# Another way to the inverse magnitude of the decays: ScalarE's approximate inverse root with one step of third order

### What is the reference?

```python
mag = np.sqrt(a_re * a_re + a_im * a_im)
scale = np.minimum(mag, 0.999) / (mag + 1e-06)
a_re_n, a_im_n = a_re * scale, a_im * scale
for t in range(S):                       # 768 steps, 4 batches, 8 heads of 48
    S_re, S_im = ar * S_re - ai * S_im + kv, ar * S_im + ai * S_re
    y[:, :, t] = q[:, :, t] @ S_re
x = y, tokens by heads                   # 3072 x 384
x = sum over 4 experts of p[:, e] * (relu(x @ w1[e]) @ w2[e])
h = x @ w_in;  out = np.maximum(0.01 * h, h) @ w_out
```

### What was edited?

ACT now computes `Abs_reciprocal_sqrt` of the squared magnitude in place of `Sqrt`. A polynomial in n_s * n_i^2, written as a square plus a constant, refines it: ACT squares, DVE multiplies, ACT squares with scale and bias, DVE adds and multiplies. The two reciprocals and the operations around them on DVE are gone. The magnitude, n_s * n_i, is now a product on DVE; POOL's `magnitude` and its slot are gone. The factor mag / (mag + 1e-6) comes from ACT alone: a square with bias, a second `Abs_reciprocal_sqrt`, and `Copy` with scale and bias. Per norm DVE has 7 instructions where it had 11, ACT 8 where it had 6. The steps have other slots.

```diff
-ACT_AT = {0: ["k1"], 1: ["n1"], 2: ["x3", "n2"], 4: ["k2", "x4"], 5: ["k3", "x5", "n3"], 6: ["x6", "n4"], 7: ["k4"],
+ACT_AT = {0: ["k1"], 1: ["n1"], 2: ["x3"], 3: ["n2"], 4: ["k2", "x4"], 5: ["k3", "x5", "n3"], 6: ["x6"], 7: ["k4", "n4"],
...
-DVE_AT = {0: ["q1"], 1: ["k1", "m1"], 2: ["+n1"], 3: ["q2", "m2", "+n2"],
-          4: ["k2", "q3", "+n3"], 5: ["m3", "k3", "q4", "+n4"], 6: ["m4", "+n5"],
-          7: ["k4", "q5", "m5", "+n6"], 8: ["k5", "q6", "+n7", "+u0", "+u1"], 9: ["m6", "+u2", "+u3", "+u4", "+u5"],
+DVE_AT = {0: ["q1"], 1: ["k1", "m1"], 2: ["+n1"], 3: ["q2", "m2"],
+          4: ["k2", "q3", "+n2"], 5: ["m3", "k3", "q4"], 6: ["m4", "+n3"],
+          7: ["k4", "q5", "m5"], 8: ["k5", "q6", "+n4", "+u0", "+u1"], 9: ["m6", "+u2", "+u3", "+u4", "+u5"],
...
-POOL_AT = {5: ["+d"], 7: ["+g"], 9: ["+t"]}
+POOL_AT = {5: ["+d"], 9: ["+t"]}
...
-TINY = 1e-18
+TINY = 2.0 ** -42
...
+ROOT_A = 0.375 ** 0.5
+ROOT_B = -ROOT_A * 5 / 3
+ROOT_C = 5 / 6
...
-            def magnitude(n):
-
-                pool.wait_ge(n_vec, n * 11 + 8)
-                pool.tensor_tensor(n_s[:], n_s[:], n_i[:], ALU.mult).then_inc(mag_rdy, 1)
...
                 elif step == 2:
-                    act.wait_ge(n_vec, n * 11 + 1)
-                    act.activation(n_m, n_s[:], ACT.Sqrt).then_inc(n_act, 1)
+                    act.wait_ge(n_vec, n * 7 + 1)
+                    act.activation(n_i[:], n_s[:], ACT.Abs_reciprocal_sqrt).then_inc(n_act, 1)
+                    act.wait_ge(n_act, n * 8 + 3)
+                    act.activation(n_t[:], n_i[:], ACT.Square).then_inc(n_act, 1)
                 elif step == 3:
-                    act.wait_ge(n_vec, n * 11 + 6)
-                    act.activation(n_t[:], n_i[:], ACT.Square).then_inc(n_act, 1)
+                    act.wait_ge(n_vec, n * 7 + 2)
+                    act.activation(n_t[:], n_t[:], ACT.Square, scale=ROOT_A, bias=root_b[:]).then_inc(n_act, 1)
+                else:
+                    act.wait_ge(n_vec, n * 7 + 4)
+                    act.activation(n_g[:], n_s[:], ACT.Square, bias=eps[:]).then_inc(n_act, 1)
+                    act.wait_ge(n_act, n * 8 + 6)
+                    act.activation(n_g[:], n_g[:], ACT.Abs_reciprocal_sqrt).then_inc(n_act, 1)
+                    act.wait_ge(n_act, n * 8 + 7)
                     act.activation(n_g[:], n_g[:], ACT.Copy, scale=-EPS, bias=1.0).then_inc(n_act, 1)
-                else:
-                    act.wait_ge(n_vec, n * 11 + 7)
-                    act.activation(n_t[:], n_t[:], ACT.Copy, scale=-0.5, bias=1.5).then_inc(n_act, 1)
...
                 elif step == 2:
-                    dve.wait_ge(n_act, n * 6 + 3)
-                    dve.scalar_tensor_tensor(n_w, n_m, EPS, n_m, ALU.add, ALU.mult).then_inc(n_vec, 1)
-                    dve.wait_ge(n_vec, i + 2)
-                    dve.reciprocal(n_w[:, 0:WIDTH // 2], n_w[:, 0:WIDTH // 2]).then_inc(n_vec, 1)
+                    dve.wait_ge(n_act, n * 8 + 4)
+                    dve.tensor_tensor(n_t[:], n_t[:], n_s[:], ALU.mult).then_inc(n_vec, 1)
                 elif step == 3:
-                    dve.reciprocal(n_w[:, WIDTH // 2:], n_w[:, WIDTH // 2:]).then_inc(n_vec, 1)
-                elif step == 4:
-                    dve.wait_ge(n_vec, i + 4)
-                    dve.scalar_tensor_tensor(n_i[:], n_m, EPS, n_w, ALU.add, ALU.mult).then_inc(n_vec, 1)
-                    dve.tensor_tensor(n_g[:], n_m, n_w, ALU.mult).then_inc(n_vec, 1)
-                elif step == 5:
-                    dve.wait_ge(n_act, n * 6 + 4)
-                    dve.tensor_tensor(n_t[:], n_t[:], n_s[:], ALU.mult).then_inc(n_vec, 1)
-                elif step == 6:
-                    dve.wait_ge(n_act, n * 6 + 6)
-                    dve.tensor_tensor(n_i[:], n_i[:], n_t[:], ALU.mult).then_inc(n_vec, 1)
-                    dve.wait_ge(n_vec, i + 8)
+                    dve.wait_ge(n_act, n * 8 + 5)
+                    dve.scalar_tensor_tensor(n_i[:], n_t[:], ROOT_C, n_i[:], ALU.add, ALU.mult).then_inc(n_vec, 1)
+                    dve.wait_ge(n_vec, i + 3)
+                    dve.tensor_tensor(n_s[:], n_s[:], n_i[:], ALU.mult).then_inc(n_vec, 1)
                     dve.scalar_tensor_tensor(turn[0][:, 0, 1:1 + WIDTH], ar, TINY, n_i[:], ALU.add, ALU.mult)\
                         .then_inc(n_vec, 1)
                     dve.tensor_tensor(turn[0][:, 1, 1:1 + WIDTH], ai, n_i[:], ALU.mult).then_inc(n_vec, 1)
                 else:
-                    dve.wait_ge(mag_rdy, n + 1)
+                    dve.wait_ge(n_act, n * 8 + 8)
                     dve.scalar_tensor_tensor(T[0][:, c % 2], n_s[:], 0.999, n_g[:], ALU.min, ALU.mult).then_inc(n_vec, 1)
```

More of the change, by code:

```diff
@@ L105, in program @@
         n_mw = sb("n_mw", [P, 2, WIDTH])
-        n_m, n_w = n_mw[:, 0], n_mw[:, 1]
         prod = n_mw[:].rearrange("p w (s j) -> p w s j", s=2)
@@ L112, in program @@
         root = sb("root", [P, 1])
+        root_b = sb("root_b", [P, 1])
+        eps = sb("eps", [P, 1])
         s_old = sb("s_old", [P, 2, NP, D])
@@ L152, in program @@
         qr_rdy = sem("qr_rdy")
-        mag_rdy = sem("mag_rdy")
         t_step = sem("t_step")
@@ L357, in _ @@
             pool.memset(v_low[:], 0.0).then_inc(v_gaps, 1)
-            def magnitude(n):
-                pool.wait_ge(n_vec, n * 11 + 8)
-                pool.tensor_tensor(n_s[:], n_s[:], n_i[:], ALU.mult).then_inc(mag_rdy, 1)
             def joins(n, c):
-                pool.wait_ge(n_vec, n * 11 + 11)
+                pool.wait_ge(n_vec, n * 7 + 7)
                 for l in range(LV):
@@ L387, in attend @@
                     diagonal(n, b, c)
-                elif what == "g":
-                    magnitude(n)
                 else:
@@ L404, in phase @@
                         split_low(piece_at(moe, j))
-            for what in ("d", "g", "t"):
+            for what in ("d", "t"):
                 attend(0, 0, what)
@@ L417, in norm @@
                     act.wait_ge(a_ld[c % 2], landed(b, c))
-                    act.wait_ge(n_vec, n * 11)
+                    act.wait_ge(n_vec, n * 7)
                     act.wait_ge(zeroed, 1)
@@ L535, in _ @@
             act.wait_ge(zeroed, 1)
-            act.activation(root[:], tiny[:], ACT.Sqrt).then_inc(rooted, 1)
+            act.activation(root[:], tiny[:], ACT.Abs_reciprocal_sqrt).then_inc(rooted, 1)
             for step in range(1, 5):
@@ L547, in _ @@
             dve.memset(tiny[:], TINY).then_inc(zeroed_v, 1)
+            dve.memset(root_b[:], ROOT_B).then_inc(zeroed_v, 1)
+            dve.memset(eps[:], EPS).then_inc(zeroed_v, 1)
             dve.memset(turn[0][:, :, 1 + WIDTH:2 + WIDTH], 1.0).then_inc(zeroed_v, 1)
-            dve.wait_ge(zeroed_v, 2)
+            dve.wait_ge(zeroed_v, 4)
             dve.memset(p_sum[:], 0.0).then_inc(zeroed, 1)
@@ L554, in _ @@
             dve.memset(qx[:], 0.0).then_inc(zeroed_v, 1)
-            dve.wait_ge(zeroed_v, 6)
+            dve.wait_ge(zeroed_v, 8)
             for hf in range(2):
                 dve.memset(heads[64 * hf:64 * hf + 64, hf:hf + 1], 1.0).then_inc(zeroed_v, 1)
-            dve.wait_ge(zeroed_v, 8)
+            dve.wait_ge(zeroed_v, 10)
             dve.memset(p_rec[:], 0.0).then_inc(zeroed, 1)
@@ L563, in norm @@
                 n = n_of(b, c)
-                i = n * 11
+                i = n * 7
                 ar, ai = (ins[:, c % 2, x].rearrange("p a b -> p (a b)") for x in (2, 3))
                 if step == 1:
-                    dve.wait_ge(n_act, n * 6 + 2)
+                    dve.wait_ge(n_act, n * 8 + 2)
                     dve.scalar_tensor_tensor(n_s[:], n_s[:], TINY * TINY, n_t[:], ALU.add, ALU.add).then_inc(n_vec, 1)
                 elif step == 2:
-                    dve.wait_ge(n_act, n * 6 + 3)
-                    dve.scalar_tensor_tensor(n_w, n_m, EPS, n_m, ALU.add, ALU.mult).then_inc(n_vec, 1)
-                    dve.wait_ge(n_vec, i + 2)
-                    dve.reciprocal(n_w[:, 0:WIDTH // 2], n_w[:, 0:WIDTH // 2]).then_inc(n_vec, 1)
+                    dve.wait_ge(n_act, n * 8 + 4)
+                    dve.tensor_tensor(n_t[:], n_t[:], n_s[:], ALU.mult).then_inc(n_vec, 1)
                 elif step == 3:
-                    dve.reciprocal(n_w[:, WIDTH // 2:], n_w[:, WIDTH // 2:]).then_inc(n_vec, 1)
-                elif step == 4:
-                    dve.wait_ge(n_vec, i + 4)
-                    dve.scalar_tensor_tensor(n_i[:], n_m, EPS, n_w, ALU.add, ALU.mult).then_inc(n_vec, 1)
-                    dve.tensor_tensor(n_g[:], n_m, n_w, ALU.mult).then_inc(n_vec, 1)
-                elif step == 5:
-                    dve.wait_ge(n_act, n * 6 + 4)
-                    dve.tensor_tensor(n_t[:], n_t[:], n_s[:], ALU.mult).then_inc(n_vec, 1)
-                elif step == 6:
-                    dve.wait_ge(n_act, n * 6 + 6)
-                    dve.tensor_tensor(n_i[:], n_i[:], n_t[:], ALU.mult).then_inc(n_vec, 1)
-                    dve.wait_ge(n_vec, i + 8)
+                    dve.wait_ge(n_act, n * 8 + 5)
```

(9 more changed lines are left out.)

### What did one profiled run look like?

How to read it: one execution, slowest core, us unless ns; L and a number is a source line. 1 busy time by engine, 2 the same in 40 slices (tenths; PEclk the granted TensorE clock), 3 DMA queues, 4 the chain that set the end, 5 groups by cost and what they waited for, 6 DMA issues and landing times.

```text
span 1754.5 us, 48275 instructions
## 1 busy us (share of the span) xinstructions
PE 1589.0 (91%) x19824; PEld 1524.3 (87%) x19824; DVE 1278.5 (73%) x2470; ACT 721.0 (41%) x1498; POOL 266.0 (15%) x287
## 2 busy tenths in 40 slices
PE   1334599999999999999999999999999999999999
PEld 1334499889999999999999999999999999999999
DVE  7989887887887877787786887787886787742221
ACT  2244445354444444344444444344444444342222
POOL 3444333330110110110110110110110110100000
PEclk9955689999999999999999999999999999999999
DMA  2686599987776776677776777677776776577866
GB/s 87 222 279 218 171 381 347 333 331 229 222 230 191 214 252 210 207 229 229 218 235 192 213 253 212 197 235 230 226 223 200 211 250 206 173 221 243 253 217 210
DMA packets 175450, 403.51 MB, mean 230 GB/s; under 512 B 30848, under 2 KB 64640, under 8 KB 175232
## 3 DMA queue, kind: packets, MB, share of 16 engines
q1 hardware_dynamic: 175232, 400.41, 71.8%
HBM read 357.88 MB, written 42.47 MB: 228 GB/s over the span
## 4 chain that ended last, share of the span: by engine, by line
PE 85%; DMA 2%; issue 1%; SPq 0%; POOL 0%; ACT 0%; DVE 0%; ACTq 0%; DVEq 0%
PE hps L946 35%; PE ops L960 34%; PE sc L850 9%; PE yps L879 2%; DMA wb<-split 1%; PE sc L918 1%; PE sc L863 1%; PE yps L884 1%; PE yps L895 1%; PE yps L881 1%; PE ops L978 1%; PE yps L904 0%; DMA wa<-split 0%; POOL w_split L396 0%; DVE acc L810 0%
## 5 line engine op out<-in xcount | busy, mean ns | idle before, releaser
L960 PE MATMUL ops<-wb,hid 128*128 128x384 f32 x3456 | 670.4, 340 | 3.6 <-DMA wb<-split 1.5
L960 PEld LDWEIGHTS ops<-wb,hid 128*128 128x128 f32 x3456 | 595.2, 188 | 12.6 <-DMA wb<-split 3.8
L946 PE MATMUL hps<-xt,wa 128*128 128x384 f32 x2304 | 448.3, 338 | 6.5 <-DMA wa<-split 3.8
L946 PEld LDWEIGHTS hps<-xt,wa 128*128 128x128 f32 x2304 | 405.1, 189 | 8.7 <-DMA wa<-split 3.9
L816 DVE TENSOR_TENSOR hid<-act_t,hid 128x384 fp32r<-128x384 f32 x384 | 215.0, 560 | 256.9 <-ACT act_t L524 175.6
L850 PEld LDWEIGHTS sc<-qx,K 64*64 64x64 f32 x9984 | 190.2, 146 | 156.0 <-issue 154.7
L524 ACT ACTIVATE hid<-hps 128x384 fp32r<-128x384 f32 x256 | 125.5, 490 | 460.0 <-PE hps L946 460.0
L850 PE MATMUL sc<-qx,K 64*64 64x32 f32 (+1 forms) x9984 | 209.2, 230 | 115.2 <-DVE A L686 64.2
L946 PE MATMUL hps<-x2t,wa 128*128 128x384 f32 x1152 | 218.2, 336 | 11.7 <-issue 11.7
L946 PEld LDWEIGHTS hps<-x2t,wa 128*128 128x128 f32 x1152 | 200.2, 188 | 13.9 <-issue 13.7
L362 POOL TENSOR_TENSOR n_s<-n_s,n_i 128x512 f32<-128x512 f32 x24 | 42.7, 1779 | 782.0 <-DVE n_i L585 782.0
(11 more groups left out here) (87 smaller groups left out, 1434.3 us busy)
## 6 DMA issues: line engine op xcount, KB each, us to landing
wa<-split SPq DMA_DIRECT2D x384, 384.0 KB, 4.1
wb<-split SPq DMA_DIRECT2D x384, 384.0 KB, 3.8
split<-w_split SPq DMA_DIRECT2D x48, 768.0 KB, 5.9
ins<-heads_in SPq DMA_DIRECT2D x48, 512.0 KB, 7.1
w_raw<-w SPq DMA_DIRECT2D x64, 192.0 KB, 5.0
vd<-values SPq DMA_DIRECT2D x24, 192.0 KB
v_own<-values SPq DMA_DIRECT2D x48, 96.0 KB
out<-acc SPq DMA_DIRECT2D x8, 576.0 KB, 3.9
```

The costliest lines, as they stand in the source:

```text
L946: mm = pe.matmul(hps[:, j % 2, 0:TB], w[:, a, k], x[:, c, k], start=(k + a + c == 0), stop=(k == KT_ - 1 and a == 1))
L960: mm = pe.matmul(ops[:, t, 0:DM], hid[:, j % RH, a, t * C:(t + 1) * C], wb[:, j % RB, c], start=first and a + c == 0, stop=last and a == 1)
```

### How long did it take before?

| what | value |
|---|---|
| time, median of 3 runs | 1761.46 us (1761.16 to 1762.22) |
| the profiled execution's own time | 1756.32 us |
| its span in the trace | 1754.5 us |
| PE busy | 1589.0 us, 91% |
| DVE busy | 1278.5 us, 73% |
| ACT busy | 721.0 us, 41% |
| POOL busy | 266.0 us, 15% |
| chain that ended last, by engine | PE 85%, DMA 2%, issue 1% |

### Faster or slower?

The changed kernel takes 1744.36 us (median of 4, 1740.98 to 1747.85) against 1761.31 us: ratio 0.99, 95% interval 0.9878 to 0.9921, some 17 us less. On another chip it took 1745.78 us against 1759.98 us, ratio 0.9912 (0.9888 to 0.9936), 14 us less. The execution whose trace follows took 1747.85 us, the slowest of its four; that of the kernel before took 1756.32 us, less than any of its timed executions, so this pair of traces shows less than the times do.

The account below looks back on a forecast made before the run. VectorE was taken to bound the stretch before the first MLP phase, TensorE the kernel from about 350 us. Lead-in 5.5 us plus chunks 1 to 3 12.5 us made 18 us, so 1743.5 us, range 1735 to 1752.

Parts of the forecast that it names:

- The lead-in, 5.5 us: Serial chain of chunk 0's norm before the first MLP phase: first turn near 13 us instead of 18.59, 5.5 us sooner.
- Only the first four norms move the end: Norms of chunks 0 to 3, before the first MLP phase, count; from about 350 us TensorE is full, cheaper VectorE work worthless.
- VectorE's work per norm, 4.9 us less: Each norm on VectorE loses two reciprocals and three 512-column operations and gains one product from POOL: 4.9 us net.
- 1.06 us of contention with POOL gone: Second rotation input on VectorE takes 0.69 instead of 1.75 us without POOL's product beside it: 5.9 us per norm in all.
- 70% of 17.7 us kept: Norms of chunks 1 to 3: ceiling 3 x 5.9 = 17.7 us, 12.5 us counted, as VectorE meets ScalarE's store waits.
- Reloads of the function table, 1.28 us at each use of the new root: ScalarE, early chunks: four reloads per chunk take back 20 us, giving about 1763 us; chance of slower 0.04.

### Why was the prediction right?

The sum was 5.5 us for the lead-in and 12.5 us for the norms of chunks 1 to 3, so 1743.5 us; measured were 1744.36 and, on another chip, 1745.78 us. The total and the place were right; the share kept in chunks 1 to 3 was put too high by the traces.

**Main cause.** The time came from the stretch ahead of the first MLP phase, where VectorE sets the pace (busy for 147.65 of the 164.2 us between the starts of chunk 0 and chunk 3 in the kernel before): chunk 3 begins at 188.83 us (187.34 us in a second trace) instead of 198.92 us, 10.1 to 11.6 us sooner. With the new norm in chunks 0 to 3 alone the kernel took 1750.1 us against 1761.4 us, 11.2 us less.

**The lead-in, 5.5 us: right.** From the end of n_s to the first turn it took 5.82 us instead of 11.33 us, as summed; the first turn starts at 12.74 us instead of 18.59 us, since the inputs also came 0.34 us sooner in that execution. The new norm in chunk 0 alone brought chunk 0 forward by 5.4 us, and chunk 3 still began 5.2 us sooner.

**Only the first four norms move the end: right for VectorE.** Three reciprocals put back into each of chunks 4 to 23 left the time at 1745.79 us, beside 1745.78 us without them. From 351 to 700 us TensorE is busy 344 of 349 us and VectorE about 245, 269 with the reciprocals.

**VectorE's work per norm, 4.9 us less, and 1.06 us of contention with POOL gone: the first right, the second wrong.** The norm's own operations took 5.0 us less per norm in chunks 1 to 3 (7.02 instead of 12.06 us), so 15.1 us in all where 17.7 us were summed; VectorE's whole busy time there fell by 20.1 us, the rest in other operations. The 1.06 us was read in the norm of chunk 3; in those of chunks 1 and 2 that rotation input took 0.68 us already. And the contention moved: without POOL's product, the new product on VectorE meets a weight split on POOL and takes 2.18 us on average, where 0.69 us is usual. The Trainium skill, "SBUF — State Buffer", section "SBUF: two separate sides", says that VectorE (with two inputs in SBUF, as here) and POOL share a pair of ports under an exclusive lock, held for a whole instruction by the one that starts first; the trace agrees, as in chunk 3's norm the product began during POOL's split and ended 0.54 us after it.

**70% of 17.7 us kept: the step that failed, by the traces.** It said that a faster VectorE would meet ScalarE's waits for weight stores. It does, but the traces kept 4.2 to 6.0 us, about 24 to 34%, where 12.5 us were counted. ScalarE's waits ahead of splits rose from 37.4 to 46.8 us between the starts of chunk 0 and chunk 3, and VectorE's waits for ScalarE's copies of Q and K from 9.4 to 26.5 us. With a third buffer for the split weights (and a fourth for the raw ones) these fell to 12.0 and 13.6 us, and the three chunks from 160.0 to 150.4 us; the kernel before gained 4.1 us there from the same buffers. Even so the change was worth 9.7 us there, less than the 12.5 us counted: VectorE's busy time rose again by 5.6 us, as splits on POOL fell beside other operations of the norm.

**What stays open.** The times fell by 14 to 17 us, the start of chunk 3 moved by 10.1 to 11.6 us, so 3 to 7 us of the timed gain can't be placed. The traced execution of the kernel before took 1756.3 us where its median was 1761.3 us, so its trace is one of a quick execution. From chunk 3 to the end it is 1555.6, 1558.4, 1560.7 and 1561.1 us in the four kernels with the old later norms, 1555.8, 1557.1 and 1557.3 us in the three traces with the new ones, and 1560.9 us with the reciprocals added to these. One execution each does not separate scatter from a part of the later norms; POOL's and ScalarE's work in them was not tried alone. That such a gap also arises without them is shown by the new norm in chunk 0 alone, where all later norms are old: 8.8 us in the times, 5.2 us at chunk 3. On the other side, with the new norm in chunks 0 to 3 alone the first transpose of `acc` on TensorE came 154.4 us after chunk 3's start, in the changed kernel 150.4 and 150.8 us; in the kernel before, with old norms throughout, it was 152.0 us. Because of the scatter the third buffer's gain in the times, 8.6 us before and 7.1 to 8.5 us after the change, does not separate the two kernels as their traces do. That the sum came out on the time is thus partly luck: the term for chunks 1 to 3 is too large by some 6.5 to 8.3 us in the traces, and 3 to 7 us that the traces don't show made up for it.

**Reloads of the function table, 1.28 us at each use of the new root, the way to end slower: fell.** The changed kernel has one load of 1.28 us, at 0.80 us. Where old and new norm stand in one kernel, one more load appears between them, 1.28 us, and the next activation starts 0.02 us after its end (203.79 + 1.28 = 205.07 against 205.09 us). The Trainium skill, "ScalarE: Activation LUTs", section "What ACT_TABLE_LOAD costs", gives 1283 ns, as here. It adds 1380 ns of drain for a switch, which this trace doesn't show.

### What carries over to other kernels?

Ask first in which stretch the engine that gets lighter sets the pace: here 4 norms of 24 counted, and 5.25 us more of VectorE work per chunk in the other 20 changed nothing. Within that stretch, don't count work that is taken away as time: look for what stands in another engine's order ahead of the next thing this engine needs, here a wait for a buffer being stored, and give it a buffer (7.1 to 8.5 us off the changed kernel's time here). Where one trace of a kernel is compared, see whether that execution was near its median before a difference of a few microseconds is explained.

### What did the hardware show unexpectedly?

TensorE at its lower clock cost nothing visible in one pair of chunks in the first phase. In the changed kernel with the third buffer, chunk 1 ran at a granted clock of 1.00 (2.4 GHz) and chunk 2 mostly at half of it (0.53 on average), after TensorE had been busy for 24.38 us of chunk 1, and the two took 51.7 and 51.2 us. The columns are bounds and length of the window, busy PE, PEld, DVE, ACT and POOL, the clock, the DMA share and GB/s:

```profile
76.50:128.20 51.70, 24.38 (x547) 22.69 (x547) 45.49 (x76) 23.39 (x39) 22.94 (x17) 1.00 0.74 265
128.20:179.40 51.20, 23.48 (x549) 21.92 (x547) 45.99 (x77) 23.41 (x39) 22.98 (x17) 0.53 0.70 239
```

A short loss of clock beside a busy TensorE is a part of the scatter. In four of the eight traces one window of 20 us shows 0.91, where all others from 340 to 1720 us show 1.00; in the changed kernel's first trace it is this one:

```profile
540.00:560.00 20.00, 18.75 (x237) 17.81 (x237) 10.00 (x18) 11.30 (x24) 0.00 (x0) 0.91 0.71 223
```

The phase that holds such a window, taken between the starts of two transposes of `acc` on TensorE, took 200.3, 200.4, 200.8 and 202.2 us in these four; the same two phases without one took 197.1 to 198.9 us in all the traces. The old and the new norm stand on both sides.
